# Attention scores with the two heads of a pair on the two halves of the partitions

## The edit

q and k are laid out once, with the first head of a pair on partitions 0 to 63 and the second on 64 to 127. Each load has half the bytes. The remainders of q and k go to a tile of their own, made with one subtraction of 128 partitions and 1152 elements a pair. Scores are three products a head over 64 rows (q_hi k_hi, q_hi k_lo, q_lo k_hi), issued in turn for the two heads. Each head's scores go to a bank of their own, in turn banks 0, 1 and 4, and the product with v has one bank (5) in place of two, so that some waits reach less far back. ScalarE's roundings for the last five pairs fall away. For the first pair the splits are made by columns (0 to 255, then the rest) in place of heads.

```diff
+SCORE_BANKS = (0, 1, 4)
+PV_BANK = 5
...
+        def score_bank(s):
+            return SCORE_BANKS[s % len(SCORE_BANKS)]
...
+                sp.dma_start(qk_sb[:, k].rearrange("p a s -> p (a s)"),
+                             qk[:, bass.ds(p * (2 * S), 2 * S)]).then_inc(qk_in[k], 16)
...
-                if p >= ACT_CASTS:
-                    pool.wait_ge(k_cast, 2 * (p - ACT_CASTS + 1))
-                g.tensor_tensor(kl[:, k], qk_sb[:, k, 1], qkh[:, at, 1].bitcast(F32),
-                                ALU.subtract).then_inc(k_split, 1)
-
-                pool.wait_ge(k_split, p)
-                if p == 1:
-                    pool.wait_ge(second_hi, 4)
-                g.tensor_tensor(qkh[0:DH, at, 0], qk_sb[0:DH, k, 0], qkh[0:DH, at, 0].bitcast(F32),
+                g.tensor_tensor(qkl[:, k].rearrange("p a s -> p (a s)"), qk_sb[:, k].rearrange("p a s -> p (a s)"),
+                                qkh[:, at].rearrange("p a s -> p (a s)").bitcast(F32),
                                 ALU.subtract).then_inc(qk_lo, 1)
-                pool.wait_ge(qk_lo, p + 1)
...
-                       in0=ps[0:m, s // 2 % BANKS, s % 2 * 2 * P:s % 2 * 2 * P + w],
+                       in0=ps[0:m, score_bank(s), 0:w],
...
-                v.tensor_copy(ot_sb[:, at, 0:m], ps[:, 4 + j % BANKS, 0:m]).then_inc(heads_copied, 1)
+                v.tensor_copy(ot_sb[:, at, 0:m], ps[:, PV_BANK, 0:m]).then_inc(heads_copied, 1)
...
-                pe.wait_ge(scores_masked, 2 * j + 2)
-                for hd in range(2):
...
-                    o = ps[0:m, j % BANKS, hd * 2 * P:hd * 2 * P + w]
-                    lhs = qkh[:, hi_buffer(n), 0, hd, t * P:t * P + m]
-                    mm(o, lhs, qkh[:, hi_buffer(n), 1, hd, first:first + w], start=True, stop=False)
-                    last = mm(o, lhs, kl[:, k, hd, first:first + w], start=False, stop=True)
+                pe.wait_ge(scores_masked, 2 * j + 2 * BANKS - 1)
+                if j == 0:
+                    pe.wait_ge(first_split, 1)
+                elif n > 0 and t == 0 or j == 2:
+                    pe.wait_ge(qk_lo, n + 1)
+                at = hi_buffer(n)
+                qh, kh, ql, kl = qkh[:, at, 0], qkh[:, at, 1], qkl[:, k, 0], qkl[:, k, 1]
+                for i, (q_, k_) in enumerate(((qh, kh), (qh, kl), (ql, kh))):
+                    for hd in range(2):
+                        last = mm(ps[0:m, score_bank(2 * j + hd), 0:w], q_[hd * DH:(hd + 1) * DH, t * P:t * P + m],
+                                  k_[hd * DH:(hd + 1) * DH, first:first + w], start=(i == 0), stop=(i == 2))
                 last.then_inc(scores_ready, 1)
...
-                if j >= BANKS:
-                    pe.wait_ge(heads_copied, j - BANKS + 1)
+                if j > 0:
+                    pe.wait_ge(heads_copied, j)
```

More of the change, by code:

```diff
@@ L125, in build @@
         att = [slot0 + PART, extra]
-        qk_sb = place("qk_raw", [P, 2, 2, 2, S], F32, att)
-        qkh = place("qk_split", [P, 3, 2, 2, S], F32R, att)
-        kl = place("k_lo", [P, 2, 2, S], F32R, att)
+        qk_sb = place("qk_raw", [P, 2, 2, S], F32, att)
+        qkh = place("qk_hi", [P, 3, 2, S], F32R, att)
+        qkl = place("qk_lo", [P, 2, 2, S], F32R, att)
         v_sb = place("v", [P, 2, V_COLS], F32, att)
@@ L256, in build @@
         qk_lo = sem("qk_lo")
-        k_split = sem("k_split")
-        k_cast = sem("k_cast")
         first_split = sem("first_split")
@@ L350, in build @@
         WARM_SECOND = 5
-        PIECES = [(1, 0), (1, 1), (0, 0), (0, 1)]
-        SPLIT_AT = [PIECES[0:2], PIECES[2:4]]
+        FIRST_COLS = ((0, 2 * P), (2 * P, S))
         ZEROS_MADE = 7
@@ L356, in build @@
         SHARE_AT = 18
-        ACT_CASTS = 11
         ALIBI_AT = 8
@@ L364, in hi_buffer @@
             return (n + 2) % 3
-        def raw_loads_of(n):
-            return 16 if n < 2 else 16 + n // 2 * 32
+        def score_bank(s):
+            return SCORE_BANKS[s % len(SCORE_BANKS)]
         def apart(eng):
@@ L567, in load_qk_hi @@
             def load_qk_hi(p):
-                parts = 1 if p >= ACT_CASTS else 2
-                pool.dma_start(qkh[:, hi_buffer(p), 0:parts].rearrange("p a h s -> p (a h s)"),
-                               qk[:, bass.ds(p * (4 * S), parts * 2 * S)]).then_inc(qk_hi[hi_buffer(p)], 16)
+                pool.dma_start(qkh[:, hi_buffer(p)].rearrange("p a s -> p (a s)"),
+                               qk[:, bass.ds(p * (2 * S), 2 * S)]).then_inc(qk_hi[hi_buffer(p)], 16)
             def split_qk(p, k):
@@ L582, in split_qk @@
                 if p > 1:
-                    pool.wait_ge(qk_in[k], raw_loads_of(p))
+                    pool.wait_ge(qk_in[k], (p // 2 + 1) * 16)
                     pool.wait_ge(qk_hi[at], (p + 1) // 3 * 16)
-                if p >= ACT_CASTS:
-                    pool.wait_ge(k_cast, 2 * (p - ACT_CASTS + 1))
-                g.tensor_tensor(kl[:, k], qk_sb[:, k, 1], qkh[:, at, 1].bitcast(F32),
-                                ALU.subtract).then_inc(k_split, 1)
-                pool.wait_ge(k_split, p)
-                if p == 1:
-                    pool.wait_ge(second_hi, 4)
-                g.tensor_tensor(qkh[0:DH, at, 0], qk_sb[0:DH, k, 0], qkh[0:DH, at, 0].bitcast(F32),
+                g.tensor_tensor(qkl[:, k].rearrange("p a s -> p (a s)"), qk_sb[:, k].rearrange("p a s -> p (a s)"),
+                                qkh[:, at].rearrange("p a s -> p (a s)").bitcast(F32),
                                 ALU.subtract).then_inc(qk_lo, 1)
-                pool.wait_ge(qk_lo, p + 1)
             g.memset(zeros[:], 0.0).then_inc(consts, 1)
@@ L859, in _, with cast @@
             act.sem_inc(aux_moved, 16 * (EARLY + 1))
-            def cast(n, a_, h, done):
+            def cast(n, a_, cols, done):
                 act.wait_ge(qk_in[n % 2], 16)
[L864 to L869, removed]
+                a.copy(qkh[:, hi_buffer(n), a_, cols], qk_sb[:, n % 2, a_, cols]).then_inc(done, 1)
+            for first, end in FIRST_COLS:
+                cast(0, 0, slice(first, end), first_q)
+            cast(1, 1, slice(0, S), second_hi)
             def soften(j):
@@ L903, in _ @@
                 if j == 0:
-                    for a_, h in SPLIT_AT[1]:
-                        cast(1, a_, h, second_hi)
+                    cast(1, 0, slice(0, S), second_hi)
                 for b in batch_due(j, EXPS_AT):
@@ L908, in _ @@
                     a.activation(exp_l[:, :, 0:E1], shift_l[:], ACT.Exp).then_inc(exps, 1)
[L909 to L914, removed]
                 if j == TURN_EARLY + 1:
@@ L1118, in _, with split_first @@
             dve.sem_inc(scores_masked, 2 * BANKS)
-            def split_first(h, done):
+            def split_first(i, done):
                 dve.wait_ge(qk_in[0], 16)
[L1123 to L1129, removed]
+                at, cols = hi_buffer(0), slice(*FIRST_COLS[i])
+                v.tensor_copy(qkh[:, at, 1, cols], qk_sb[:, 0, 1, cols]).then_inc(first_k, 1)
+                dve.wait_ge(first_k, i + 1)
+                v.tensor_tensor(qkl[:, 0, 1, cols], qk_sb[:, 0, 1, cols], qkh[:, at, 1, cols].bitcast(F32), ALU.subtract)
+                dve.wait_ge(first_q, i + 1)
+                v.tensor_tensor(qkl[:, 0, 0, cols], qk_sb[:, 0, 0, cols], qkh[:, at, 0, cols].bitcast(F32),
                                 ALU.subtract).then_inc(done, 1)
@@ L1629, in pv @@
                         c0, v0 = hd * turned_width(t) + i * m, (kb * 2 + hd) * DH
-                        last = mm(ps[hd * DH:(hd + 1) * DH, 4 + j % BANKS, 0:m], v_sb[0:w, n % 2, v0:v0 + DH],
+                        last = mm(ps[hd * DH:(hd + 1) * DH, PV_BANK, 0:m], v_sb[0:w, n % 2, v0:v0 + DH],
                                   pt_sb[0:w, j % SOFT_DUOS, c0:c0 + m], start=(i == 0), stop=(i == len(blocks) - 1))
@@ L1667, in _ @@
             for j in range(DUOS + LAGS):
+                if j == 1:
+                    for k in range(WARM_SECOND):
+                        mm(ps[:, PV_BANK, 0:2 * P], ident[:], mask[:], start=True, stop=True)
                 if j < DUOS:
@@ L1894, in parts, with turned @@
         return both[:, :, order].reshape(P, -1)
-    def twice(x):
-        t = x.reshape(B * PAIRS, 2, S, DH).transpose(3, 0, 1, 2)[:, :, None]
-        return np.concatenate([t, t], axis=0)
+    def turned(x):
+        return x.reshape(B * PAIRS, 2, S, DH).transpose(1, 3, 0, 2)
     v = np.zeros((B * PAIRS, 2, QT * P, DH), np.float32)
@@ L1909 @@
     arrays = {
-        "q_k_turned": np.concatenate([twice(inputs["q"]), twice(inputs["k"])], axis=2).reshape(P, -1),
+        "q_k_turned": np.stack([turned(inputs["q"]), turned(inputs["k"])], axis=3).reshape(P, -1),
         "v_tiles": v.reshape(B * PAIRS, 2, QT, P, DH).transpose(3, 0, 2, 1, 4).reshape(P, -1),
```

## What the kernel has to compute

```python
scores = scale * np.matmul(q, k.transpose(0, 1, 3, 2))      # q, k: (4, 8, 576, 64)
scores = np.where(mask, scores + bias[None], -1000000000.0) # mask: 0 <= i - j < 128
scores = scores - np.max(scores, axis=-1, keepdims=True)
attn = np.exp(scores)
attn = attn / (np.sum(attn, axis=-1, keepdims=True) + 1e-09)
return np.matmul(attn, v)
```

## The kernel as it stood

| what | value |
|---|---|
| median of 3 runs | 1194.38 us (1193.63 to 1199.29) |
| the profiled execution | 1194.13 us, span 1192.5 us |
| busy: TensorE, its weight loads | 1165.0 us (98%), 1019.9 us (86%) |
| busy: VectorE, ScalarE, GpSimd | 703.8, 436.6, 799.4 us |
| attention's stretch | about 10 to 160 us |
| moved by DMA | 181.75 MB |
| loads of q and k for rounding (GpSimd's queue) | 9 shown with 1152.0 KB each, 10.2 us to landing |
| raw loads of q and k (SyncE's queue) | 14 shown with 576.0 KB each, 6.4 us to landing |

### Its profile

The page is one execution under the profiler, slowest core; times in us unless marked ns, Lnnn a source line. Parts: engine busy times, 40 slices in busy tenths (PEclk is TensorE's granted clock), DMA queues, the critical chain, the costliest instruction groups (busy, mean ns, idle before and its releaser), DMA issues.

```text
span 1192.5 us, 19315 instructions
## 1 busy us (share of the span) xinstructions
PE 1165.0 (98%) x6456; PEld 1019.9 (86%) x6457; DVE 703.8 (59%) x1589; ACT 436.6 (37%) x920; POOL 799.4 (67%) x541
## 2 busy tenths in 40 slices
PE   7999899999999999999999999999999999999996
PEld 6877777888878889999999999999999999999995
DVE  6777875222222266666666666666666666666664
ACT  6777741111211243333333333333333333333330
POOL 7568775666666766568668776587678676666662
PEclk9999999999999999999999999999999999999999
DMA  9998978788888521222212232122111221111111
GB/s 294 336 316 246 334 271 305 291 321 318 315 316 319 192 72 71 81 80 80 80 71 72 80 115 82 51 90 80 71 71 71 89 107 71 71 58 56 65 36 53
DMA packets 47853, 181.75 MB, mean 152 GB/s; under 512 B 10016, under 2 KB 16160, under 8 KB 32032
## 3 DMA queue, kind: packets, MB, share of 16 engines
q1 hardware_dynamic: 28880, 111.95, 26.9%
q0 software_dynamic: 9536, 56.64, 13.4%
q10 hardware_dynamic: 9360, 12.17, 2.9%
HBM read 161.45 MB, written 19.36 MB: 152 GB/s over the span
## 4 chain that ended last, share of the span: by engine, by line
PE 79%; DMA 7%; issue 5%; POOL 4%; DVE 2%; ACT 1%; POOLq 1%; SPq 0%; DVEq 0%; ACTq 0%
PE ps L1860 33%; PE ps L1803 29%; DMA w_raw<-weights 3%; PE ps L1717 3%; PE ps L1701 3%; PE ps L1630 3%; POOL w_split L647 3%; DMA w_split<-weights 3%; PE ps L1646 2%; PE ps L1614 2%; PE ps L1602 1%; DMA qk_raw<-q_k_turned 1%; PE ps L1603 1%; POOL k_lo L587 0%; PE ps L1756 0%
## 5 line engine op out<-in xcount | busy, mean ns | idle before, releaser
L1556 DVE SCALAR_TENSOR_TENSOR out_sums<-ps,share_token,out_sums 128x512 f32<-128x512 f32 x270 | 202.4, 750 | 130.7 <-PE ps L1860 129.4
L1803 PE MATMUL ps<-x_hi,w_hi 128*128 128x384 f32 x672 | 225.4, 335 | 1.2 <-DVE h_lo L1540 1.2
L1803 PE MATMUL ps<-x_lo,w_hi 128*128 128x384 f32 x672 | 225.4, 335 | 0.0
L1860 PE MATMUL ps<-w_hi,h_hi 128*128 128x512 f32 x576 | 225.4, 391 | 0.0
L1860 PE MATMUL ps<-w_hi,h_lo 128*128 128x512 f32 x576 | 225.1, 391 | 0.0
L1803 PE MATMUL ps<-x_hi,w_lo 128*128 128x384 f32 x672 | 225.1, 335 | 0.0
L1860 PE MATMUL ps<-w_lo,h_hi 128*128 128x512 f32 x576 | 225.0, 391 | 0.0
L765 POOL TENSOR_TENSOR w_lo<-w_raw,w_hi 128x1024 fp32r<-128x1024 f32 x48 | 115.2, 2400 | 157.1 <-ACT w_hi L1030 157.0
L647 POOL TENSOR_TENSOR w_split<-w_raw,w_split 128x2048 fp32r<-128x2048 f32 x30 | 137.9, 4601 | 65.0 <-DMA w_split<-weights 41.0
L1057 ACT ACTIVATE h_hi<-ps 128x384 fp32r<-128x384 f32 x192 | 90.3, 492 | 207.1 <-DVE ps L1525 152.9
L760 POOL TENSOR_TENSOR w_lo<-w_raw,w_hi 128x1024 fp32r<-128x1024 f32 x48 | 116.0, 2416 | 55.2 <-ACT w_hi L1041 55.2
(11 more groups left out here) (233 smaller groups left out, 1862.0 us busy)
## 6 DMA issues: line engine op xcount, KB each, us to landing
w_raw<-weights SPq DMA_DIRECT2D x80, 1024.0 KB, 4.8
w_split<-weights POOLq DMA_DIRECT2D x32, 1024.0 KB, 8.5
qk_split<-q_k_turned POOLq DMA_DIRECT2D x9, 1152.0 KB, 10.2
qk_raw<-q_k_turned SPq DMA_DIRECT2D x14, 576.0 KB, 6.4
v<-v_tiles SPq DMA_DIRECT2D x16, 320.0 KB, 5.6
y_sorted<-y ACTq DMA_DIRECT2D x20, 256.0 KB, 4.4
x_rows<-x_by_expert ACTq DMA_DIRECT2D x19, 256.0 KB, 5.1
x_by_expert<-zeros SPq DMA_DIRECT2D x16, 260.0 KB, 9.4
```

Of the source, the lines that this page charges most:

```text
L1556: v.scalar_tensor_tensor(out=a_, in0=ps[:, 4 + t % 3, :], scalar=share_, in1=a_, op0=ALU.mult, op1=ALU.add).then_inc(acc_done, 1)
L1803: last = mm(ps[:, bank, 0:HALF_T], wt[:, w, c * P:(c + 1) * P], xt[:, c, x, :], start=(k == 0), stop=(k == 3 * KC - 1))
L1860: last = mm(ps[:, 4 + t % 3, :], ht[:, f, t * P:(t + 1) * P], wt[:, f, :], start=(k == 0), stop=(k == n - 1))
```

## Timing with the edit

The kernel now needs 4.9% more time.

The kernel became slower: median 1258.1 us (1249.69 to 1270.98, 4 runs) against 1196.79 us in the runs beside it, a ratio of 1.0493 with a 95% interval of 1.0457 to 1.0529. The ratio leaves out the execution of 1270.98 us as a slow one; the three others have a median of 1255.81 us, and the experiments are compared with this value. The profiled execution took 1260.39 us, with a span of 1258.6 us.

The account below looks back on a forecast made before the run. The prediction took TensorE to set the pace in attention and summed 3 (scores) + 3 (idling given back) + 2 (first products) - 1 (stricter waits) = 7 us saved, giving 1187 us, between 1175 and 1202.

Parts of the forecast that it names:

- the one on the waits: Attention: scores wait for the previous duo's first mask (0.42 us on VectorE), second product for a single bank's copy; 1 us lost.
- The step that the 64-row form saves 0.04 us a duo, 3 us: Score products in attention: six of 64 rows, heads side by side, replace four; 0.04 us saved a duo, 3 us.
- the price taken, 0.08 us: Scores of each duo: entering and leaving the split form, taken as about half the 0.16 us seen at L1630.
- The steps on lighter loads: Attention: one subtraction a pair, half the bytes, shorter L587 waits give back 3 us of TensorE idling; first products 2 us.
- the 2 us given: Start of attention: the first products need fewer columns and half the load, saving 2 us.
- the weight stream behind attention holds back little: Behind attention: the weight stream may hold back little of the gain, since loads get lighter; no size given.
- The way to the other side that was named: Scores: heads do not overlap, six steps cost 0.72 us, 80 duos lose 27 us, 1216 us; slower by over 0.5%: 0.19.

## Review

### Why the prediction was wrong

The forecast was 1187 us; measured were 1258.1 us, 5% slower than before.

The step that failed is the one on the waits: that the scores' wait for the first mask of the duo before, and the single bank of the product with v, would cost 1 us. The wait for the mask is where most of the outcome comes in (no wait of the product with v shows in the trace). The main cause is a chain of three links. GpSimd's subtraction of 2.63 us holds up small VectorE operations that fall beside it (0.24 us became 2.85). The new wait passes this on: TensorE waits 14.0 us in attention for the mask, up to 3.4 us at a time. And behind each of the four waits of 2.8 to 3.4 us its clock drops to 1.2 GHz, for 114 us of attention's 219. With the subtraction cut into eight pieces, and nothing else changed, the clock stayed full and the kernel took 1201.55 us in place of 1255.81 (the median of the three executions that the ratio rests on). Set alone into the kernel before, the two stricter waits cost 7 us (1202.54 against 1195.15 us) and not 1, with 9.1 us of waiting for the mask and one stretch of 7 us at the lower clock. The rest of the loss goes with what the changed kernel adds: five held operations of 2.5 to 3.2 us, where the kernel before has one over 2 us, and longer stretches at the lower clock. Looser waits in the changed kernel were not tried. I had put the price of the wait at VectorE's own work, from an average of many masks; the average hides the few operations that are held, and no term stood for the clock.

The sizes roughly add up, against a kernel with the same layout, pieces and 128-row products, whose attention ends at 163.2 us: in 114 us at the lower clock a pair takes 16.7 us in place of 9.58, so by estimate there is a loss of 114 * (1 - 9.58 / 16.7) = 49 us; the waits for the mask are 14.0 and not 6.7 us, 7 more; the form costs 8.1 us. That is 64 of 65.5 us. The 49 are worked out from two pairs that took 16.7 us each, and not measured apart.

The step that the 64-row form saves 0.04 us a duo, 3 us, had the wrong sign. It was right that the heads overlap (two products in a step of 0.12 us, so three steps and not four or six) and right to expect a price for entering and leaving the split form; but the price taken, 0.08 us, was too small: 0.12 us were saved and about 0.30 spent. The section from the back product to the turn grew from 0.82 to 1.00 us at full clock, and a pair from 8.96 to 9.58 us. Measured as the end of attention at full clock, beside a kernel that differs only in having four score products over 128 rows (which mix the two heads), the form costs 8.1 us. Over the whole kernel the two medians lie only 1.4 us apart (1201.55 and 1200.18 us), in part since the other kernel took 3 us longer behind attention, for a reason left open; the rest is the spread between executions of one kernel. The Trainium skill ("TensorEngine Tiling (Array Packing)", section "Key Properties") states that a change of the tiling mode, unlike one of the tile, drains TensorE. The gaps of 0.45 and 0.21 us on both sides of the scores, 0.25 and 0.12 before, agree with it.

The steps on lighter loads held. The first back product starts at 17.0 us in place of 18.7, near the 2 us given; GpSimd's waits for loads and for ScalarE (8.5 and 4.4 us) are gone from its subtraction. With the subtraction in pieces and four products over 128 rows attention ends 0.7 us ahead of the kernel before in spite of 6.7 us of waits for the mask, so by estimate these parts bring some 7 us, which the stricter waits take away again. That the weight stream behind attention holds back little held as well: from the end of attention it is 1030 us after and 1029 before.

The way to the other side that was named, heads that do not overlap, with 1216 us, is not what happened; the kernel became slower by a way that was not named.

The lighter work probably had a part in the timing of the holds. At the first long wait, the subtraction of this pair had waited for its loads in the kernel before and begun at 46.26 us, after the VectorE operation at 43.79; in the changed kernel it begins at 43.80, right beside the operation at 43.68. That the loads' lightness is what brings the two together is read from the traces alone; no run took it apart.

### What to carry to other kernels

When a change takes a buffer away (a PSUM bank, a slot), price the wait by the longest time that the releasing engine is ever late and not by its mean: a hold of 2.4 us on VectorE beside a long GpSimd operation did not reach TensorE with one more buffer, and holds of this kind, passed on, led to a kernel that is 5% slower. Long elementwise operations on GpSimd that run beside many small VectorE ones are better issued in pieces (here 54 us for one edit, in a kernel whose other engines wait for VectorE). And splitting TensorE's array for a short group of products pays for two changes of form each time; here 0.12 us saved a duo against 0.30 spent at full clock.

### What the runs showed of the hardware

- Behind each of TensorE's ten waits of 2.3 to 3.6 us in attention, in three kernels, its clock fell to 1.2 GHz, and it did not come back when the engine was busy again at once. With the 64-row products it stayed low for 31, 3, 44 and 38 us, with 128 rows for 10, 10, 7, 7 and 3 us, and in the old layout for 7 us behind a wait of 2.3 us. Waits of up to 1.55 us at full clock in attention had no low stretch behind them. Behind attention shorter waits had one at times: with 128 rows and pieces the clock was low for 3.4 us after waits of 1.0 and 1.4 us some 2 us apart.
- Busy time did not show it: TensorE was busy for 98% of the span before and 97% after. Only the granted clock, and the duration of like products (0.28 and 0.42 us for the same score), tell the two levels apart.
- In the changed kernel five VectorE operations of 5 to 80 elements a partition took 2.5 to 3.2 us beside GpSimd's 2.63, and that of 80 had taken 0.24 in the kernel before. Each ended with the subtraction, though the four longest are recorded as starting 0.1 to 0.5 us ahead of it. Beside pieces of 144 columns the longest seen at the same place was 0.50 us.
